# Eight experts and a dense MLP in blocks of 128 rows instead of 288 tokens an expert

**Profiler page.** The page is one execution under the profiler, slowest core; times in us unless marked ns, Lnnn a source line. Parts: engine busy times, 40 slices in busy tenths (PEclk is TensorE's granted clock), DMA queues, the critical chain, the costliest instruction groups (busy, mean ns, idle before and its releaser), DMA issues.

```text
span 999.7 us, 21390 instructions
## 1 busy us (share of the span) xinstructions
PE 907.8 (91%) x8236; PEld 849.8 (85%) x8236; DVE 637.2 (64%) x1674; ACT 339.9 (34%) x1065; POOL 319.7 (32%) x306
## 2 busy tenths in 40 slices
PE   6898999832699999999999999999999999999995
PEld 6687878731599988998999899889989998999995
DVE  4465857568588956765776577567657665772342
ACT  2647777730334142124213311421242133115211
POOL 4453645400440154027104501540262046015301
PEclk9769999975699999999999999999999999999998
DMA  7756551052352320212112121202121121202000
GB/s 161 161 128 155 124 140 49 18 159 81 101 177 62 98 81 25 86 46 73 49 57 76 53 85 32 78 25 85 46 72 49 55 77 55 86 27 83 25 1 24
DMA packets 122542, 76.64 MB, mean 77 GB/s; under 512 B 64328, under 2 KB 105288, under 8 KB 122440
## 3 DMA queue, kind: packets, MB, share of 16 engines
q1 hardware_dynamic: 119368, 65.83, 24.1%
q0 software_dynamic: 3072, 9.44, 3.2%
HBM read 65.81 MB, written 9.44 MB: 75 GB/s over the span
## 4 chain that ended last, share of the span: by engine, by line
PE 71%; DVE 14%; ACT 4%; SPq 3%; DMA 3%; issue 2%; POOL 2%; DVEq 0%; ACTq 0%; POOLq 0%
PE banks L872 18%; PE banks L874 17%; PE banks L873 16%; DVE onehot L1117 6%; SPq L198 3%; PE banks L890 3%; DVE place L1114 2%; PE banks L267 2%; ACT prob L513 2%; PE banks L881 2%; PE banks L356 2%; POOL w1s L1414 1%; DVE place L1115 1%; PE banks L304 1%; PE banks L255 1%
## 5 line engine op out<-in xcount | busy, mean ns | idle before, releaser
L1381 ACT CAST hid<-act 128x288 fp32r<-128x288 f32 x128 | 55.5, 433 | 338.9 <-DVE act L1214 338.9
L872 PE MATMUL banks<-hid,wout 128*128 128x288 f32 x512 | 155.1, 303 | 0.0
L874 PE MATMUL banks<-hid,wout 128*128 128x288 f32 x512 | 152.7, 298 | 0.0
L873 PE MATMUL banks<-hid,wout 128*128 128x288 f32 x512 | 151.2, 295 | 0.0
L872 PE MATMUL banks<-xy,win 128*128 128x288 f32 x480 | 143.6, 299 | 0.0
L873 PE MATMUL banks<-xy,win 128*128 128x288 f32 x480 | 141.9, 296 | 0.0
L874 PE MATMUL banks<-xy,win 128*128 128x288 f32 x480 | 141.3, 294 | 0.0
L1422 POOL DMA_INDIRECT turning<-x_rows,id_new x24 | 22.6, 941 | 351.4 <-DVE id_new L1188 346.6
L1414 POOL TENSOR_TENSOR w1s<-raw,w1s 128x512 fp32r<-128x512 f32 x62 | 85.7, 1382 | 130.2 <-ACT w1s L1349 130.2
L1212 DVE TENSOR_SCALAR neg<-banks,alph 128x288 f32<-128x288 f32 x128 | 66.2, 517 | 95.8 <-PE banks L874 84.1
L873 PEld LDWEIGHTS banks<-hid,wout 128*128 128x128 f32 x512 | 96.7, 189 | 0.0
(11 more groups left out here) (196 smaller groups left out, 2063.4 us busy)
## 6 DMA issues: line engine op xcount, KB each, us to landing
raw<-in_moe_w SPq DMA_DIRECT2D x128, 256.0 KB, 3.1
qn<-in_q SPq DMA_DIRECT2D x48, 96.0 KB, 2.3
kn<-in_k SPq DMA_DIRECT2D x48, 96.0 KB, 2.4
vn<-in_v SPq DMA_DIRECT2D x4, 1152.0 KB
x_rows<-xs SPq DMA_DIRECT2D x24, 192.0 KB, 2.2
raw<-in_moe_w_in SPq DMA_DIRECT2D x16, 256.0 KB, 3.6
raw<-in_moe_w_out SPq DMA_DIRECT2D x16, 256.0 KB, 4.1
vw<-in_v SPq DMA_DIRECT2D x16, 204.0 KB
```

The lines of the kernel that those rows point to most:

```text
L872: nc.tensor.matmul(out_ap, a_hi, b_hi, start=start, stop=False)
L873: nc.tensor.matmul(out_ap, a_lo, b_hi, start=False, stop=False)
L874: return nc.tensor.matmul(out_ap, a_hi, b_lo, start=False, stop=stop)
L1381: nc.scalar.copy(hid[:, (FC + j) % 3, 0, :], act[:, j % 2, :]).then_inc(h_hi, 1)
```

**Starting point.**

| | us |
|---|---|
| median of three runs | 1010.21 (1002.21 to 1022.61) |
| profiled execution | 1001.38, span 999.7 |
| attention | 0 to 208 |
| first routing, gather and first turn | 208 to 261 |
| passes | 91.8 each (906 to 987 for the last, which routes nothing) |
| last matmul to end | 13 |

**Task.**

```python
x = attention(q, k, v)                       # 2304 x 512, downsampled + local window, 8 heads
logits = x @ w_gate                          # 2304 x 8
# greedy over all logits, largest first; an expert takes at most cap = 2304 // 8 = 288 tokens
for e in range(8):
    mask = assigned == e
    h = np.maximum(x[mask] @ w1[e], 0.0)     # layer one:  512 -> 1024
    y[mask] = h @ w2[e]                      # layer two: 1024 -> 512
h = y @ w_in                                 # layer three: 512 -> 2048
g = np.maximum(h, 0.0) + alpha * np.minimum(h, 0.0)
out = g @ w_out                              # layer four: 2048 -> 512
```

**Patch.** The tokens of the experts, in their order of closing, are treated as one stream for layers three and four. The list LEFT holds how many tokens lie over from the pass before, CHUNK how many a pass works on in its second half: 256, 256, 256, 384 and again so, with 0, 32, 64, 96 left over before each. Layers one and two stay at 288. Layer three has the same number of matmuls, of CHUNK columns each. Layer four has the tokens as weights: for each block of 128 tokens, three matmuls with 512 columns of w_out moving. Its result has tokens on the partitions, so turning back (pe_turn_back, oT, ob, act_rows) goes; ACT and DVE copy the two or three blocks into rows, the buffer of the gathered rows, and two or three scatters of 128 rows follow. Leftover columns of y are copied to the front of xy at the end of each pass (act_left, dve_left), and their ids are kept (id_left). Slots start at LEFT, gathers take 128, 128 and the remaining rows.

Routing has 128 partitions and 18 groups: the first one (even batches) or two (odd ones) tiles of each batch are cut in pieces of 32 tokens, whose logits go to partitions 96 to 127; the gate for such a tile takes 12 matmuls instead of four. token_id is filled by ten more instructions on POOL at the start.

```diff
-        for c in range(DC):
-            last = nc.tensor.matmul(pG[0:T, x * E:(x + 1) * E], xT[:, x % 3, c, :], wg[:, c, :],
-                                    start=(c == 0), stop=(c == DC - 1))
+        if x < CUT[b]:
+            for i in range(T // 32):
+                at = (x * (T // 32) + i) * E
+                for c in range(DC):
+                    last = nc.tensor.matmul(pG[T:T + 32, at:at + E], xT[:, x % 3, c, 32 * i:32 * i + 32], wg[:, c, :],
+                                            start=(c == 0), stop=(c == DC - 1))
...
+    LEFT, CHUNK = [0], []
+    for _ in range(E):
+        CHUNK.append((LEFT[-1] + CAP) // SLOTS * SLOTS)
+        LEFT.append(LEFT[-1] + CAP - CHUNK[-1])
+    BLOCKS = [n // SLOTS for n in CHUNK]
...
-        out_ap = pH[j % 2][:, 0:CAP]
+        out_ap, y = pH[j % 2][:, 0:CHUNK[k]], xy[:, :, :, 0:CHUNK[k]]
         if j == 0:
+            if LEFT[k] > 0:
+                e.wait_ge(left_hi, lefts_to(k))
+                e.wait_ge(left_lo, lefts_to(k))
...
         r = (FC + j) % 3
-        for c in range(DC):
-            last = three(pY[c][:, 0:CAP], wout[:, 0, j, c * 128:(c + 1) * 128], wout[:, 1, j, c * 128:(c + 1) * 128],
-                         hid[:, r, 0, :], hid[:, r, 1, :], j == 0, j == FC2 - 1)
+        for i in range(BLOCKS[k]):
+            tokens = slice(i * SLOTS, (i + 1) * SLOTS)
+            last = three(pY[i], hid[:, r, 0, tokens], hid[:, r, 1, tokens], wout[:, 0, j, :], wout[:, 1, j, :],
+                         j == 0, j == FC2 - 1)
...
-            if back and BACK <= s < BACK + JT:
-                pe_turn_back(e, k - 1, s - BACK)
...
+    def dve_left(e, k):
+        e.wait_ge(h_in_psum, k * NC)
+        e.wait_ge(y_lo, k * DC)
+        at = CHUNK[k - 1]
+        v.tensor_copy(xy[:, 1, :, 0:LEFT[k]], xy[:, 1, :, at:at + LEFT[k]].bitcast(F32)).then_inc(left_lo, 1)
...
-        v.tensor_copy(id_now[:], id_new[:]).then_inc(ids_kept, 1)
...
+        if LEFT[k] > 0:
+            v.tensor_tensor(id_now[:, 0:1], id_f[:, 0:1], id_left[:], ALU.add).then_inc(ids_kept, 1)
+        else:
+            v.tensor_copy(id_now[:, 0:1], id_f[:, 0:1]).then_inc(ids_kept, 1)
+        v.tensor_copy(id_now[:, 1:JT], id_f[:, 1:JT]).then_inc(ids_kept, 1)
+        e.wait_ge(ids_kept, 3 * k + 1)
+        v.tensor_copy(id_left[:], id_f[:, JT - 1:JT]).then_inc(ids_kept, 1)
...
+            v.tensor_copy(rows[:, i, :], pY[i]).then_inc(o_dve, 1)
...
             if s == FC2 and more:
+                if LEFT[k + 1] > 0:
+                    dve_left(e, k + 1)
                 dve_x(e, k + 1, 0)
...
-    T, J = 96, 1 << max(DIGIT_BITS)
+    TILE, SLOTS, T, J = 96, 128, 128, 1 << max(DIGIT_BITS)
     NT = B * S // T
```

More of the change, by code:

```diff
@@ L637, in make_route_consts @@
-    g.memset(f["ones"][:], 1.0).then_inc(made, 1)
-    g.memset(f["ones_row"][:], 1.0).then_inc(made, 1)
-    g.memset(f["before"][:], 1.0).then_inc(made, 1)
-    e.wait_ge(made, 9)
+    n, tiles, at, cut_at = 7, NT * T // TILE // B, 0, 0
+    for t in ("ones", "ones_row", "before"):
+        g.memset(f[t][:], 1.0).then_inc(made, 1)
+    e.wait_ge(made, n)
+    for b in range(B):
+        cut, n = b % 2 + 1, n + 1
+        g.iota(f["token_id"][0:TILE, at:at + tiles - cut, 0], pattern=[[1, tiles - cut]], base=b * tiles + cut,
+               channel_multiplier=0, allow_small_or_imprecise_dtypes=True).then_inc(made, 1)
+        e.wait_ge(made, n)
+        n += 1
+        g.iota(f["token_id"][TILE:T, cut_at:cut_at + 3 * cut, 0], pattern=[[1, cut], [0, 3]], base=b * tiles,
+               channel_multiplier=0, allow_small_or_imprecise_dtypes=True).then_inc(made, 1)
+        e.wait_ge(made, n)
+        at, cut_at = at + tiles - cut, cut_at + 3 * cut
@@ L793, in experts, with blocks_to, by_act_to, by_dve_to @@
     USED_LEAD = NC - FC
+    def blocks_to(k):
+        return sum(BLOCKS[:k])
+    def by_act_to(k):
+        return sum((n + 1) // 2 for n in BLOCKS[:k])
+    def by_dve_to(k):
+        return sum(n // 2 for n in BLOCKS[:k])
+    def lefts_to(k):
+        return sum(LEFT[i] > 0 for i in range(k + 1))
+    def stores_to(k, j):
+        return 16 * sum(n > j for n in BLOCKS[:k])
+    def slots_of(k, j):
+        return LEFT[k] if j == 0 else 0, min(SLOTS, LEFT[k] + CAP - SLOTS * j)
     DELAY = 2
@@ L985, in pe_fourth, with pe_pass @@
             last.then_inc(h_used, 1)
-    def pe_turn_back(e, k, j):
-        if j == 0:
-            e.wait_ge(oT_act, (k + 1) * DC // 2 + ONE)
-            e.wait_ge(oT_dve, (k + 1) * DC // 2 + ONE)
-        else:
-            e.wait_ge(o_out, k * JT + j)
-        for c in range(DC):
-            last = nc.tensor.transpose(pX[0][0:T, c * 128:(c + 1) * 128], oT[:, c, j * T:(j + 1) * T], ident[:])
-        last.then_inc(o_turned, 1)
-    def pe_pass(e, k, more, back):
+    def pe_pass(e, k, more):
         for s in range(FIRST):
@@ L1313, in vector @@
         e.wait_ge(alpha_in, 16)
[L1314 to L1317 removed]
+        for k in range(E):
+            dve_pass(e, k, k < E - 1)
     def unit_dst(n_local, resident, part):
```

269 lines of the change are left out of this document (141 added, 128 removed).

**After the run.** New time over old: 0.968, so faster.

| | before | after |
|---|---|---|
| median of four executions each | 1012.89 | 972.88 (967.11 to 980.01) |
| ratio | | 0.968 (95%: 0.962 to 0.975) |
| profiled execution | 1001.38, span 999.7 | 980.01, span 978.3 |
| attention, to the start of the last copy of logits | 207.7 | 219.6 |
| behind attention, to the end | 792.0 | 758.7 |

What follows compares the result with a forecast made beforehand. The prediction took the passes to be bound by PE (TensorE). Its terms summed to -33.0 us, from 1001.4 to 968; it was put at 972, between that and 977, with an own range of 958 to 984 and 956 to 990 for 8 in 10.

Steps and rivals of the forecast that it cites:

- first halves, seven routing passes, to the first matmul of layer three: First half of each routing pass: dropped transposes, shorter comparisons and fewer routing matmuls shorten the path, -17.5 us in all.
- border to layer three and piece 10, same passes: Between layers two and three: comparison before y's low halves 0.4 us shorter, piece 10's matmuls 0.2; -4.2 in all.
- layers three and four: Second half of the passes: layer four's 864 wider matmuls for 1536 save time; -8 us taken for both layers.
- L901, list of rows: PE's matmuls for the list of rows: 18 in place of 24, -1.4 us over seven passes.
- DVE late in second halves: Short passes' second halves: PE waits for DVE, 1.5 us in pass 0 and 0.3 in each other; +3.
- first routing, logits, gather: Before the passes: first routing -2.8 us by shorter DVE and PE work, second logits copy and gathers +0.4.
- fixed gap: Layers three and four: 0.013 us between matmuls at any width; layer three unchanged, layer four 195.5 us, -8.8.
- load floor: Layers three and four: 0.133 us is the weight load, so 256 columns cost that too; +10.3 and -20.0, together -9.7.
- rival 3: Layers three and four: matmuls cost by their columns, so layer four gives nothing; +8, 978 us; chance 0.10.
- Rival 2: First half of passes: POOL's chain takes most of the gain, 1.2 us a pass for 3.1; +13, 983; chance 0.13.
- rival 4: First half of passes: DVE's comparisons collide with POOL's weight work in all five chains; 1022 us; chance 0.04.
- Rival 1: Second half of short passes: DVE becomes the bound, 3 us in each of six; +18, 988 us; chance 0.12.

Runs made afterwards that it cites:

- e7: After, with POOL making only the left 256 of 512 columns of each low half of w1 and w2 from pass 1 on; 945.6 us in one execution.
- e10: After, with POOL's four operations of units 5 to 8 made as two of 256 columns each, in every pass including pass 0; 963.6 us, ratio 0.963.
- e8: After, with each of POOL's low-half operations made as two of 256 columns, in all units; 961.6 us, ratio 0.955.
- e4: After, with blocks of 96 tokens for 128, so layer four makes 1152 matmuls for 864; 1045.1 us in one execution.
- e1: Before, with only the gate of the first one or two tiles of a batch cut in pieces of 32 tokens; 1014.5 us, ratio 1.013.

**Why the prediction was right, and where its terms were off.**

972 us was forecast and 972.9 measured. The sum is best held against the time behind attention, where -33.3 us was measured. The part of the sum that lies there is -34.5 (all but the gate). That the total came within 1 us is luck: executions of after lie up to 13 us apart, and behind attention terms that were put too high and too low make up for each other:

| term | forecast | measured | from |
|---|---|---|---|
| first halves, seven routing passes, to the first matmul of layer three | -17.5 | -17.5, and +3.0 for two falls of the clock | start of a pass to the first matmul of layer three: 32.7 to 30.2 us |
| border to layer three and piece 10, same passes | -4.2 | -2.9 | rows below, less 0.16 by the width of layer three |
| layers three and four | -8 | -4.4 | spacings above |
| L901, list of rows | -1.4 | -4.1 | 18 in 0.61 us for 24 in 1.20, seven times |
| DVE late in second halves | +3 | +1.2 | pass 0: 0.52, 0.40 and 0.30 us |
| rest of pass 0 | 0 | +1.8 | 86.5 for 93.0, -6.5, where short passes without a fall have -9.5; less the 1.2 above |
| first routing, logits, gather | -2.4 | -4.6 | last logits to POOL's second w1s: 58.1 to 53.5 |
| last pass | -1.3 | -2.1 | 90.35 to 100.9 to the end, less +15.8 for 384 columns and the tail |
| tail | -2.7 | -3.1 | last matmul to the end, 12.9 to 9.8 |
| not accounted for | | -0.6 | |
| sum behind attention | -34.5 | -33.3 | |
| gate | +1.5 | not resolved | |

**Price of a matmul: right in kind, too large in size.** Of the three accounts, the fixed gap asked for 0.120 us at 256 columns and the load floor for 0.133. The rows have 0.120, so the load floor is refuted and so is cost strictly by columns (rival 3), by which 256 columns would cost 0.133 x 256 / 288 = 0.118 and 512 0.236; they cost 0.120 and 0.230. But the gap isn't fixed. Over the columns at 2.4 GHz it is 0.013 us at 256 and at 288, 0.0155 at 384 and 0.017 at 512. Layer four takes 864 x 0.2305 = 199.2 us for 204.3, a gain of 5.1 where 8 were put, and layer three with its 384-column steps gives 0.7 back (1152 x 0.1195 + 384 x 0.1755 = 205.1; 0.1195 is the mean of more such steps). The two together gave 4.4 for 8, about halfway to rival 3. (Averaged over the whole trace, layer four's spacings are 0.134 us before and 0.232 after, by which its gain is 6.0.) The step that failed is the one from a gap read at one width to a gap for all. The Trainium skill (TensorE: Matmul & The Clock Gate, "LDWEIGHTS (loading the stationary operand)") puts a load at 107 ns, by which 256 columns would just not be bound; the trace agrees with that. By the same page's gap of 2.5 ns ("Wait — 56ns, not 53.3ns?") the three widths would be 0.109, 0.1625 and 0.216, and the trace disagrees at each.

**First half: the reading of who is waited for held.** PE's removed work shortened the path only where PE wasn't waiting, and the wait before piece 2 grew, from 1.20 to 1.49 us (1.4 forecast), the one term that an account by PE's busy time would have had with the wrong sign. POOL's w1s at the start grew too, from 0.38 to 0.53. These 2.5 us a pass end at the first matmul of layer three, and 2.5 of the forecast's 3.1 belong to that stretch. Not all of its parts are right: it let DVE's chain decide at pieces 6 and 8, where PE idled for only 0.07 and 0.20 us in before and not at all in after, so that behind piece 2 it was mostly PE's own work that went.

The other 0.6 a pass were for the border and piece 10. DVE's comparison is shorter there by 0.39 us (answers to the earlier trace rows, timeline of DVE, after):

```profile
472.60 1.36 DVE L1155 TENSOR_TENSOR onehot<-place,digit_at 128x1152 bf16<-128x1152 f32 x1
473.88 1.54 DVE L1245 TENSOR_TENSOR xy<-banks,xy 128x288 fp32r<-128x288 f32 x4
```

On PE, from the first matmul of layer three to piece 10, before:

```profile
575.00 0.29 PE L877 MATMUL banks<-xy,win 128*128 128x288 f32 x1
...
577.76 0.86 PE L890 MATMUL banks<-onehot,choice 96*8 96x64 bf16 x24
```

and after:

```profile
473.44 0.28 PE L927 MATMUL banks<-xy,win 128*128 128x256 f32 x1
...
475.79 0.69 PE L940 MATMUL banks<-onehot,choice 128*8 128x64 bf16 x18
```

2.76 us became 2.35, of which 0.16 is the width of layer three's twelve matmuls, and the group itself takes 0.62 us to the next matmul for 0.79. So the total is 2.9 us a pass for 3.1. Rival 2 (983) put 1.2 here and is out; rival 4, DVE caught in all five chains, is out for the same reason.

**Rival 1, DVE as the bound of short second halves**, is refuted by the window of pass 2: PE is busy 50.40 of 50.40 us with DVE at 38.84. The +3 had no row under it that showed PE late; 1.2 in pass 0, where DVE also splits the resident weights, is what there is of it. The longest of its three waits, after:

```profile
317.91 0.50 PE L922 MATMUL banks<-wout,hid 128*128 128x512 f32 x1 [0.52 <-DVE hid L1267]
```

The copies of leftover columns, costed at nothing, do lie in that cover: one of 0.35 us stands on DVE at 519.22, ahead of the low half of the turned x, in the window where PE has no idle time. The long passes take 103.6 us, where about 100 were forecast; layers three and four at 384 columns cost 15.8 us more than at 288 by the spacings above.

**Terms too small.** The list of rows was priced as a count (24 to 18, a quarter less). After (timeline of PE):

```profile
505.41 0.61 PE L951 MATMUL banks<-ids,onehot 128*128 128x6 bf16 x18
```

The 24 of before span 1.20 us. The matmuls went from 96 to 128 partitions and weight columns as well, and each costs 0.034 us for 0.050. No run here isolates why a bf16 block of 128x128 is cheaper to load than one of 96x96. The Trainium skill (TensorE: Matmul & The Clock Gate, "Weight-path perf modes — Fast Weight Load (FWL) and DoubleRow") states a condition that fits: weights load about twice as fast when there are 128 columns of them and their type isn't fp32. It would have spoken for this part, and was missed. The list of rows is the largest error in proportion, and with the first routing (-4.6 for -2.4), of the opposite sign, it hides the error in layers three and four.

**What wasn't in the sum at all** is attention's variation with the clock. Between two profiles of the same kernel it moved by 6 us (219.6 and 225.5), and the profiled execution of after missed the forecast 968 by 12 us for it alone. Putting the forecast at 972, between the profiled execution and the other runs, was the one allowance for it. The -33 to -34 us behind attention explain most of the 40 between the medians; the rest is within that variation.

**The falls of the clock** in passes 1 and 4 weren't foreseen. The wait was known, and forecast to grow. With the wait before piece 2 gone the falls from pass 1 on were gone too (e7 to e10), but where the wait stays the fall comes in some passes and not in others.

**What to carry to other kernels.**

Price a removed operation by who waits at that spot: where PE stands waiting for DVE, work taken from PE only lengthens the wait, and it takes the shortening of DVE's chain beside it to be paid. When short DVE operations show three to seven times their usual length, look at which POOL operation ends just before they do. Splitting it there, and only there, gave 14 to 16 us behind attention in after and 11.5 in before, with more work for POOL; 1.2 to 1.5 us of each are a fall of the clock in pass 0 that can be missing without the split. And cut a span that varies with the clock at a fixed event, so that the part in dispute is compared by itself.

**What the runs showed of the hardware.**

- **DVE and POOL.** A short DVE operation on SBUF operands that meets a running subtraction of POOL ends just after that subtraction does: 0.18 us became 1.21 beside operations of 1.28 us, and 0.65 beside operations of 0.73. Operations with an operand in PSUM (L1238) kept their 0.44 to 0.46 us next to the same work. The Trainium skill (SBUF — State Buffer, "SBUF: two separate sides") states this: the port pair that the two share is held for a whole instruction, and the other side blocks; the traces agree for short operations with two SBUF operands. One row doesn't fit it as it stands: the comparison of 2.90 us in e8 has its start before POOL's pair and still ends 1.2 us behind both halves. The traces show the delay for L1152 too, a tensor_scalar (0.24 us, up to 1.33).
- **Gap between matmuls.** 0.013 us at 256 and 288 columns, 0.0155 at 384, 0.017 at 512 (0.018 over the whole trace), each matmul with a weight load of its own. A stationary block of 96 columns saves nothing over one of 128 (0.23 us with either, e4).
- **The clock after a wait.** After PE had stood still for 1.4 to 2.2 us the clock was at half for about 3 us, beginning within some 2 us of the wait's end, in some passes and not in others with the same wait (passes 1 and 4 of after fell; 2, 3, 5 and 6 did not, in both profiles). In pass 0 before fell behind 2.12 us and e1 did not behind 2.11. With the waits gone no pass has it from pass 1 on (e7 to e10). What decides between two equal waits stays open.
